# Order of work in a mixing stage: angles before weight rests, rests of u before the next angles, the first token half first, theta between the channel halves

## What was changed

It orders the work anew, adds no operation and takes none away. DMA queue: the first two moves of x stand in front of two weight loads. VectorE: in the first batch `turn` and `x_block` stand in front of the rests of the token weights; the rests of u of the second half stand in front of the next batch's first `turn`; the `z_split` that follows it stands between the output tiles of the two halves. TensorE: in the last token step of a batch both parts of the first token half come before those of the second, and `y_half` is given after the former; theta of the next batch stands between the halves of the channel product; theta of the very first step stands in front of the gated layer's last product, and the wait for that product's evictions behind the second theta. ScalarE: the first waves and highs come earlier among the evictions.

```diff
@@ -1287,11 +1287,11 @@
             sp.wait_ge(sp_prod, PRIME + B * 8)
             for s in (1, 2, 3):
                 token_rows(s)
+            x_move(0)
+            x_move(1)
             sp.wait_ge(g_rest, PRIME + B * 8)
             token_rows(5)
             sp.dma_start(wch_raw[:, LO], rows(wch_dram, 0, KX)).then_inc(ch_in, 16)
-            x_move(0)
-            x_move(1)
             sp.wait_ge(o_prod, PRIME + B * 6)
             token_rows(4)
             x_move(2)
@@ -1425,8 +1425,10 @@
                     if last and i == 5:
                         wtok_highs(0)
                 for i, (j, h) in enumerate(outs):
-                    if last and i == KX + 1:
+                    if last and i == KX:
                         turn_waves(0, 0)
+                    if last and i == KX + 2:
+                        turn_highs(0, 0)
                     settle(act, quarter_made, 1)
                     act.wait_ge(o_prod, PRIME + b * 6 + i + 1)
                     copy(xT[:, j, bass.ds(b * S + h * HALF, HALF)], ps[:, bk.bank(O0 + i), 0:HALF]).then_inc(o_out, 1)
@@ -1453,7 +1455,6 @@
             with act.Fori(1, B - 1) as b:
                 mlp(b, False, False)
             mlp(B - 1, False, True)
-            turn_highs(0, 0)
             mix(0, True, False)
             with act.Fori(1, B - 1) as b:
                 mix(b, False, False)
@@ -1584,10 +1585,10 @@
 
             def mix(b, first, last):
                 for s in range(1, NS):
+                    turn(b, s)
+                    x_block(b * NS + s + 2)
                     if first:
                         wtok_rests(s)
-                    turn(b, s)
-                    x_block(b * NS + s + 2)
                     z_split(b, s)
                 if first:
                     wch_rests()
@@ -1601,14 +1602,14 @@
                 u_rests(b, 0, 2)
                 for d in range(KX):
                     u_add(b, 1, d)
+                for d in range(KX):
+                    u_rests(b, 1, d)
                 if not last:
                     turn(b + 1, 0)
                     x_block((b + 1) * NS + 2)
-                for d in range(KX):
-                    u_rests(b, 1, d)
-                if not last:
-                    z_split(b + 1, 0)
                 for i, (h, j) in enumerate(tiles):
+                    if not last and i == KX:
+                        z_split(b + 1, 0)
                     dve.wait_ge(c_prod, PRIME + b * 6 + i + 1)
                     dve.wait_ge(stored[h], PRIME + b * 16)
                     stt(out=ob[:, h, j], in0=psy(j, h), scalar=0.0, in1=xcol(b, h, j), op0=ALU.max, op1=ALU.add)\
@@ -1621,8 +1622,8 @@
             x_block(0)
             x_block(1)
             turn(0, 0)
+            z_split(0, 0)
             x_block(2)
-            z_split(0, 0)
             dve.wait_ge(o_out, PRIME + B * 6)
             for b in range(B):
                 mix(b, b == 0, b == B - 1)
@@ -1709,8 +1710,7 @@
                 if first:
                     pe.wait_ge(wout_rest, 1)
                 for i, (j, h) in enumerate(outs):
-                    if last_batch and i == KX:
-                        pe.wait_ge(g_bias, PRIME + B * 8)
+                    if last_batch and i == 0:
                         pe.wait_ge(th_rest, 1)
                         theta(0, 0)
                     free(b, O0 + i)
@@ -1726,28 +1726,35 @@
                 t, r = b * NS + s, s % 2
                 if s == 0:
                     pe.wait_ge(c_out, PRIME + b * 6)
-                for n in (0, 1):
-                    pe.wait_ge(z_rest, PRIME + 2 * t + n + 1)
-                    for h, d in tiles:
+                parts = [(n, tiles) for n in (0, 1)] if s < NS - 1 else \
+                    [(n, [hd for hd in tiles if hd[0] == h]) for h in (0, 1) for n in (0, 1)]
+                for i, (n, part) in enumerate(parts):
+                    if i < 2:
+                        pe.wait_ge(z_rest, PRIME + 2 * t + n + 1)
+                    for h, d in part:
                         last = three(mm, psy(d, h), lambda a: zs[:, a, r, n, d * P:d * P + P],
                                      lambda a: wtok(a, s, n, h * HALF, HALF),
                                      s == 0 and n == 0, s == NS - 1 and n == 1)
-                        if s == NS - 1 and n == 1 and h == 0 and d == KX - 1:
-                            last.then_inc(y_half, 1)
+                    if s == NS - 1 and i == 1:
+                        last.then_inc(y_half, 1)
                 last.then_inc(z_used, 1)
 
             def mix(b, first, last_batch):
                 for s in range(NS):
                     if s < NS - 1:
+                        if first and s == 0:
+                            pe.wait_ge(g_bias, PRIME + B * 8)
                         theta(b, s + 1)
+                    if first and s == 0:
+                        pe.wait_ge(o_out, PRIME + B * 6)
                     if first:
                         pe.wait_ge(wtok_rest, s + 1)
                     tokens(b, s)
-                if not last_batch:
-                    theta(b + 1, 0)
                 if first:
                     pe.wait_ge(ch_rest, 1)
                 for i, (h, j) in enumerate(tiles):
+                    if i == KX and not last_batch:
+                        theta(b + 1, 0)
                     for k in range(KX):
                         if j == 0:
                             pe.wait_ge(u_rest, b * 6 + h * KX + k + 1)
@@ -1760,7 +1767,6 @@
             with pe.Fori(1, B - 1) as b:
                 mlp(b, False, False)
             mlp(B - 1, False, True)
-            pe.wait_ge(o_out, PRIME + B * 6)
             mix(0, True, False)
             with pe.Fori(1, B - 1) as b:
                 mix(b, False, False)
```

## The computation

```python
x = ...            # gated layer's output: (gated @ w_out), 4 x 768 x 384
theta = x @ w_theta
cos_t, sin_t = (np.cos(theta), np.sin(theta))
zr = x * cos_t
zi = x * sin_t
yr = np.einsum('ts,bsd->btd', w_tok_r, zr)
yi = np.einsum('ts,bsd->btd', w_tok_i, zi)
u = x + (yr + yi)
return u + np.maximum(u @ w_ch, 0.0)
```

## The kernel as it stood

| what | value |
|---|---|
| time, median of 3 runs | 862.91 us (862.69 to 862.93) |
| the profiled execution, and its span | 864.81 us, 863.1 us |
| PE, PEld busy | 794.3 us (92%), 731.4 us (85%) |
| DVE, ACT, POOL busy | 586.6 us (68%), 448.3 us (52%), 330.1 us (38%) |
| mixing stage, 620 to 650 us: PE busy, granted clock | 26.02 us of 30.00, 1.00 |
| 660 to 670 us: PE busy, granted clock | 8.03 us of 10.00, 0.88 |
| 690 to 700 us: PE busy, granted clock | 10.00 us of 10.00, 1.00 |
| triples of matmuls 128x384 in the token product, start to start | 0.52 us at full clock |

### Profiler output for the unedited kernel

The page is one execution under the profiler, slowest core; times in us unless marked ns, Lnnn a source line. Parts: engine busy times, 40 slices in busy tenths (PEclk is TensorE's granted clock), DMA queues, the critical chain, the costliest instruction groups (busy, mean ns, idle before and its releaser), DMA issues.

```text
span 863.1 us, 28313 instructions
## 1 busy us (share of the span) xinstructions
PE 794.3 (92%) x12144; PEld 731.4 (85%) x12144; DVE 586.6 (68%) x1092; ACT 448.3 (52%) x856; POOL 330.1 (38%) x388
## 2 busy tenths in 40 slices
PE   1588999999999998899999999999898999999998
PEld 1477878878778787689999999999898999999997
DVE  5678999999999998658346256257376845756644
ACT  6758888888888786355233242243334323223221
POOL 8868788898787853041000000000012121221220
PEclk9979999999999999899999999999999999999999
DMA  8113211111211101110000000001632222221311
GB/s 298 55 54 115 56 57 52 56 51 54 60 44 56 35 22 58 77 57 1 1 1 1 0 0 0 1 11 55 206 97 46 72 57 47 82 52 30 101 29 55
DMA packets 63524, 47.49 MB, mean 55 GB/s; under 512 B 40624, under 2 KB 57520, under 8 KB 63408
## 3 DMA queue, kind: packets, MB, share of 16 engines
q1 hardware_dynamic: 63408, 45.79, 17.9%
HBM read 36.27 MB, written 9.44 MB: 53 GB/s over the span
## 4 chain that ended last, share of the span: by engine, by line
PE 53%; DVE 25%; ACT 9%; issue 8%; DMA 2%; POOL 2%; SPq 1%; DVEq 0%; ACTq 0%; POOLq 0%
PE dense_ps L1114 15%; PE dense_ps L1116 15%; PE dense_ps L1115 15%; DVE w_more L697 6%; DVE t L701 5%; DVE state_pair L742 3%; ACT t L481 2%; DVE g_pair L1582 1%; DVE state L733 1%; DVE ul_pair L726 1%; DVE yf L746 1%; ACT ul_pair L481 1%; PE extra_ps L916 1%; ACT n_high L481 1%; PE z_ps L895 1%
## 5 line engine op out<-in xcount | busy, mean ns | idle before, releaser
L1332 POOL TENSOR_TENSOR vn_f<-vn_f 128x384 f32<-128x384 f32 x24 | 24.4, 1016 | 391.5 <-DMA vn_f<-x_rows 220.1
L1114 PE MATMUL dense_ps<-w_spatial_pair,vn_pair 128*128 128x384 f32 x336 | 112.5, 335 | 1.4 <-DVE vn_pair L1570 1.4
L1115 PE MATMUL dense_ps<-w_spatial_pair,vn_pair 128*128 128x384 f32 x336 | 112.3, 334 | 0.0
L1116 PE MATMUL dense_ps<-w_spatial_pair,vn_pair 128*128 128x384 f32 x336 | 112.2, 334 | 0.0
L697 DVE TENSOR_TENSOR w_more<-t_ps,ident_band_lower 64x256 f16<-64x256 f32 x192 | 80.0, 417 | 3.4 <-PE t_ps L877 0.9
L701 DVE STREAM_TRANSPOSE t<-z 128x512 f16<-128x512 f16 x96 | 65.0, 694 | 4.5 <-ACT z L481 4.4
L1371 ACT ACTIVATE vn_f<-vn_f,quarter 128x384 f32<-128x384 f32 x24 | 14.8, 617 | 101.5 <-DVE vn_f L1564 101.5
L1114 PEld LDWEIGHTS dense_ps<-w_spatial_pair,vn_pair 128*128 128x128 f32 x336 | 63.1, 188 | 2.2 <-issue 2.2
L1115 PEld LDWEIGHTS dense_ps<-w_spatial_pair,vn_pair 128*128 128x128 f32 x336 | 63.1, 188 | 0.0
L1116 PEld LDWEIGHTS dense_ps<-w_spatial_pair,vn_pair 128*128 128x128 f32 x336 | 63.1, 188 | 0.0
L1570 DVE TENSOR_TENSOR vn_pair<-vn_f,vn_pair 128x384 fp32r<-128x384 f32 x48 | 30.1, 633 | 46.1 <-ACT vn_pair L1339 46.1
(11 more groups left out here) (222 smaller groups left out, 2519.6 us busy)
## 6 DMA issues: line engine op xcount, KB each, us to landing
qT_in<-in_q SPq DMA_DIRECT2D x24, 256.0 KB, 2.6
k_in<-in_k SPq DMA_DIRECT2D x24, 192.0 KB, 2.3
v_in<-in_v SPq DMA_DIRECT2D x24, 192.0 KB, 2.5
x_rows<-vn_f SPq DMA_DIRECT2D x96, 48.0 KB, 2.1
vn_f<-x_rows SPq DMA_DIRECT2D x24, 192.0 KB, 2.3
outT<-g_f SPq DMA_DIRECT2D x6, 576.0 KB, 3.0
w_spatial_f<-in_w_spT SPq DMA_DIRECT2D x3, 768.0 KB, 6.1
w_in_f<-in_k SPq DMA_DIRECT2D x3, 576.0 KB, 7.5
```

The costliest lines, as they stand in the source:

```text
L1114: mm(out, lhs(LO), rhs(HI), start=first, stop=False)
L1115: mm(out, lhs(HI), rhs(LO), start=False, stop=False)
L1116: return mm(out, lhs(HI), rhs(HI), start=False, stop=last)
```

## Expected

The prediction took TensorE to set the time, with only its waits to be won. First batch -8.0 us, between batches -0.9 us and last batch -1.3 us sum to -10.2 us, 852.7 us; range 850.0 to 856.5 us.

## Timing with the edit

The edit saved 1.1% of the run time.

The changed kernel takes 854.0 us (median of four, 852.26 to 855.29) against 862.92 us before (median of four): the ratio is 0.9891, 95% interval 0.9864 to 0.9919, about 9 us less. The profiled execution took 854.70 us with a span of 853.0 us; before it was 864.81 us with 863.1 us.

A forecast was written before the change was run, and what follows sets the result against it.

The forecast's parts named there:

- First batch: First batch of the mixing stage: the chain of angles gets shorter and rows of x start earlier, -8.0 us.
- 7.0 us of waits: First batch: TensorE's weight loads wait 8.2 us in six pieces, of which 1.2 us were kept for what stays.
- 1.0 us back from the clock: First batch: 1.0 us regained from the clock, which was 0.88 from 660 to 670 us.
- The way from turn to second z: Chain of one step with the turn in front: turn to second z takes 5.8 us, plus one rest.
- Transitions: Between batches: 2.2 us of waits for rests of u go, 1.6 us returns, some 0.3 us stays: -0.9 us.
- Last batch: Last batch: its 1.3 us of waits go, the first token half ending 3.1 us, not 1.6 us, ahead: -1.3 us.

## Afterwards

### Why the prediction was right

It said 852.7 us, 10.2 us less, in three terms; measured were 854.0 us, 8.9 us less. In TensorE's record of the mixing stage (one profiled execution of each kernel) the same three terms are 7.75, 0.62 and 1.11 us.

**First batch: 8.0 us forecast, 7.75 us measured, and this is the main cause of the gain.** The forecast was that TensorE waited because a chain of angles came every 8.48 us against 7.8 us of matmuls, and because the rows of x landed late at the start. Both were shown. In the changed kernel with the token weights' rests put back in front of the turn, the 8.49 us came back and the first batch took 3.1 us more; in the kernel before with only those two swapped, the turns stood 7.80 us apart, waiting for TensorE, and the batch took 4.7 us less. With the first moves of x put back behind two weight loads, the rows' way back was issued 3.2 us later, and the batch took 3.9 us more, 1.5 us of it through a lower clock in one step. The two parts do not add up exactly (3.1 and 3.9 us undone alone, 7.75 us together). That the waits of one partly hide behind the other's is likely but not shown, and the clock fell in different places; how much of the 0.75 us is which was not separated. That the sum came so close is in part luck, as its two pieces erred in opposite ways. The forecast was 7.0 us of waits (8.2 less 1.2 that stay) and 1.0 us back from the clock. The 36 matmuls of the sixth step took 1.56 us longer before than after, where they ran at full clock; the waits therefore fell by some 6.2 us (69.76 less 62.01 less 1.56). And the clock did not fall in that step when the wait in front of it was put back, so its 1.56 us are not a sure consequence of the wait.

**Inside that term two sizes were off, without harm.** The way from turn to second z was taken as 5.8 us, from a transition. In the first batch of the kernel with the swap alone, it is 6.7 us from a turn's start to the start of the second z rest (643.54 to 650.25), since GpSimd's products run beside the weight rests there and one takes 2.28 us instead of 1.01 us. That still fits under 7.8 us. And some 2.7 us of waits stay in the first batch (62.01 us against 59.3 us of matmuls, 342 at 0.1733 us), not 1.2 us: among them 0.8 us in front of the third token product, for a third move of x that was issued behind five weight loads and landed late (GpSimd idle 7.34 us for it), and 0.5 to 0.7 us each in front of the sixth step and of the channel product.

**Transitions: 0.9 us forecast, 0.62 us measured.** The forecast was that the 2.2 us of waits for rests of u go, but that theta between the channel halves makes the turn late, and that the outputs of the second half, placed behind the z rests, hold up the next token products for about 1.6 us. The trace shows such a wait at each of the three places, 1.5 to 1.6 us by TensorE's starts and ended by an output tile. With the z rests put behind the outputs the wait was gone and the kernel took 849.13 us, ratio 0.983 to before against 0.9891 with the change: the change gave back some 4.6 us here through one placement. The transitions after the second and third batch gained 0.45 and 0.53 us; the one after the first lost 0.36 us, since its channel product waits 0.67 us for rests of u, which stand on VectorE behind the split of the channel weights (1.36 us), work that only the first batch has; the forecast left that out. And the 2.2 us were the weight loads' waits: by TensorE's starts a transition held 1.9 to 2.0 us of waits before (14.37 to 14.50 us against 12.48 us of matmuls), so there was less to win. The rests of u and theta were not put back on their own; their share is read from the trace.

**Last batch: 1.3 us forecast, 1.11 us measured** (0.78 us at its end, 0.33 us in its token steps, where the kernel before waited 0.45 us). The waits for rests of u are gone there, as the first token half now ends 18 matmuls, 3.1 us, ahead of the channel product. No run undid this alone, but it is the only part of the change that acts in the last batch.

The range, 850.0 to 856.5 us, held all four runs; 0.85 us of the difference between the two profiled spans lay ahead of the stage and belongs to no term.

### What to carry to other kernels

Lay the chain of one step (from an engine's first instruction of a step to its first of the next) beside the work that the limiting engine has for a step; if it is longer, look in each engine's order for work of another chain that stands in front, and move that behind. Where a producer's last result and a consumer's buffer release share an engine, put first the one whose input is ready first: here three output tiles that were ready, or nearly so, stood behind two rests that were not, and that cost 1.5 us a batch. When a wait names an instruction that needed nothing new, look at what stood in front of it on its engine.

### What the runs showed of the hardware

**A VectorE instruction with two inputs in SBUF and a product on GpSimd hold each other up** (SBUF is the on-chip memory beside PSUM). All rests of u before, and after (shortest, median and longest duration in ns, then the first and the last start in us):

```profile
L1582 DVE TENSOR_TENSOR g_pair<-xT,g_pair x24: 516/557/1367, 674.8 to 853.7; 128x384 fp32r<-128x384 f32 x24
```

```profile
L1583 DVE TENSOR_TENSOR g_pair<-xT,g_pair x24: 545/550/562, 665.7 to 843.3; 128x384 fp32r<-128x384 f32 x24
```

Before, three of them ran beside GpSimd's products and took 3.08 us together, and it was for these that TensorE waited between batches. After, they run ahead of the next turn and take 1.49 us. The other way round, with the whole change, GpSimd's product takes 2.27 us beside a weight rest that began 0.32 us earlier; alone it takes 1.01 us:

```profile
639.93 1.72 DVE L1480 TENSOR_TENSOR w_spatial_pair<-w_spatial_f,w_spatial_pair 128x1536 fp32r<-128x1536 f32 x1
640.08 0.51 ACT L1372 ACTIVATE vn_f<-vn_f 128x384 f32<-128x384 f32 x1
640.25 2.27 POOL L1332 TENSOR_TENSOR vn_f<-vn_f 128x384 f32<-128x384 f32 x1 [3.93 <-ACT vn_f L1371]
```

The output tiles, which read one input from PSUM, are not slowed beside the same GpSimd products (three in 1.45 us at 733.95 us, 1.48 us elsewhere). The Trainium skill says so in "SBUF — State Buffer", section "Who interferes with whom": a VectorE instruction with two SBUF inputs contends with a GpSimd instruction that reads SBUF, one with at most one SBUF input, outside VectorE's two-port modes, does not, and the order of issue decides who is held up. The trace agrees, with these numbers.

**After a wait of the same length the clock fell in one run and not in another.** In front of the sixth step of the first batch TensorE waited 1.97 us in the kernel before, and 1.98 us in the changed kernel with the weight rests put back. Before (the wait; then stretch, length, busy time of the engines, granted clock, DMA):

```profile
667.07 0.41 PE L1114 MATMUL dense_ps<-v_u_pair,vn_pair 128*128 128x384 f32 x1 [1.97 <-DVE vn_pair L1570]
```

```profile
667.00:669.00 2.00, 1.93 (x8) 1.96 (x9) 1.41 (x2) 2.00 (x4) 0.00 (x0) 0.65 0.26 45
669.00:671.00 2.00, 2.00 (x8) 2.00 (x7) 2.00 (x3) 1.32 (x2) 0.00 (x0) 0.50 0.33 98
```

and with the weight rests put back:

```profile
660.38 0.41 PE L1114 MATMUL dense_ps<-v_u_pair,vn_pair 128*128 128x384 f32 x1 [1.98 <-DVE vn_pair L1571]
```

```profile
662.00:664.00 2.00, 2.00 (x13) 2.00 (x13) 2.00 (x3) 1.63 (x3) 0.00 (x0) 1.00 0.38 98
```

0.50 is the 1.2 GHz level, 1.00 the 2.4 GHz one. In front of the first step the longer wait was not always the one that slowed the clock: it stayed at 1.00 after 2.69 us in the kernel before, and fell to 0.50 after 2.24 us in the kernel with the turn in front alone. With the moves of x back behind the loads it fell there after 3.42 us:

```profile
624.00:626.00 2.00, 1.78 (x9) 1.78 (x10) 1.93 (x5) 1.54 (x2) 0.00 (x0) 0.86 0.94 281
626.00:628.00 2.00, 2.00 (x8) 2.00 (x7) 1.97 (x4) 1.03 (x2) 0.39 (x1) 0.50 0.97 274
```

and the step of token products took 7.92 us in place of 6.38 us. What decides it these runs do not show. So a term for the clock is a chance, not a sure part of a sum.
